# Attention beside a two-layer MLP: units of one head pair become whole batches of four head pairs

### What does this kernel compute?

```python
# r, k, v, w: (4 batches, 8 heads, 768 tokens, 48), fp32; u: (8, 48)
for t in range(S):                          # gated linear attention
    cur = einsum('bhd,bhe->bhde', u[None] * kt, vt)
    y[:, :, t] = einsum('bhd,bhde->bhe', rt, state + cur)
    state = wt[:, :, :, None] * state + einsum('bhd,bhe->bhde', kt, vt)
x = y as (3072 tokens, 384)
h = x @ w_in                                # 384 -> 2048
x = (h * clip(h + 3, 0, 6) / 6) @ w_out     # -> 384
xn = x / sqrt(mean(x * x) + 1e-6) * rms_g
g = xn @ w_gate                             # 384 -> 1536
out = (silu(g) * (xn @ w_val)) @ w_out2     # -> 384
```

### What does the change do?

A group is now a whole batch: four head pairs at once. Scan, product with r and product with k are one VectorE instruction each for 4 pairs; the reciprocal stays one per pair. Scores are eight matmuls per group, each on the 48 partitions of one head (row tiles), the two heads into two banks. Outputs come out transposed: value or state is the loaded operand, padded to 64 columns for the values, and the two heads go to partitions 0 to 63 and 64 to 127 of one bank (column tiles). The transposes of y are gone; the rows of the fourth pair are carried by six small DMAs per group into the gaps of xs, and the rows of w_in are reordered on the host to suit. The bonus is no longer a product with v on GpSimd: ScalarE writes it on the diagonal of att, and VectorE copies the masked scores over it. Keys are transposed undecayed and the state is decayed after the sum. Pass e+1 begins its first up product before the last down product of pass e, and evicts the old pass inside it. The stage of units alone is two groups, and most pieces of the weights are split in pass 0, low parts half by VectorE. The loops over passes are unrolled.

The diff, cut to the new code (removed lines are those of the kernel above):

```diff
...
+        def score_banks(g):
+            return ps_o[0:2] if g == 1 else ps_s
+        def key_bank(g):
+            return ps_h[g] if g < 2 else ps_c
+        def sum_bank(g):
+            return ps_s[1] if g == 0 else ps_s[0]
+        def y_bank(g):
+            return ps_o[2] if g == 0 else ps_c
...
+        def slot(g):
+            return g % 2
+        def batch(g):
+            return g % B
+        def is_first(g):
+            return g < B
+        def has_state(g):
+            return g < GROUPS - B
+        STATE_INCS = 3
+        def state_taken(eng, g):
+            need(eng, s_state, STATE_INCS * (min(g, GROUPS - B - 1) + 1))
+        def keys_taken(eng, s, g):
+            need(eng, s, min(g, GROUPS - B - 1) + 1)
...
+        def cycles(c):
+            steps = {0: [(INV2, c * B - 1)]}
+            for b in range(B):
+                for phase in (MEET, SUMS, INV1, INV2):
+                    steps.setdefault(4 * b + 1 + phase, []).append((phase, c * B + b))
+            return steps
+        half_a = {0: [(SUMS, 0)], 1: [(INV1, 0)], 2: [(INV2, 0)], 3: [(MEET, 1)], 4: [(SUMS, 1)], 5: [(INV1, 1)],
+                  6: [(INV2, 1)], 7: [(MEET, 2)], 8: [(SUMS, 2)], 9: [(INV1, 2)], 10: [(INV2, 2)],
+                  12: [(MEET, 3)], 13: [(SUMS, 3)], 14: [(INV1, 3)]}
...
+        def landed(eng, sems, g, dmas, pads=0):
+            eng.wait_ge(sems[slot(g)], 16 * dmas * (g // 2 + 1) + 16 * pads)
         block = ctx.enter_context(nc.Block())
...
+            def move_y3(g, par):
+                sp.wait_ge(s_x1lo, 2 * (g + 1))
+                cols = slice(batch(g) * C, (batch(g) + 1) * C)
+                for j in range(2):
+                    for k in range(KT):
+                        rows = slice(HI2 * j + D, HI2 * (j + 1))
+                        sp.dma_start(xs[rows, par, :, k, cols].bitcast(F32), y3[HI2 * j + GAP * k:HI2 * j + GAP * (k + 1), :, :].bitcast(F32)).then_inc(s_x1mv, 16)
...
+            def run1(e, steps, par):
+                for s in range(NF1):
+                    for phase, g in steps.get(s, ()):
+                        if phase == INV2 and g + 4 < GROUPS:
+                            load_dec(g + 4)
+                            load_rk(g + 4)
+                    for phase, g in steps.get(s, ()):
+                        if phase == MEET:
+                            if s == 1:
+                                store_x2(e - 1)
+                            move_y3(g, par)
+                        if phase == SUMS:
+                            if g + 2 < GROUPS:
+                                load_val(g + 2)
+                            if g + 4 < GROUPS:
+                                load_rkn(g + 4)
+            for g in range(2):
...
+                load_rk(g)
+                sp.dma_start(rkt[D:HI2, g, :, :, :], padT[:, PAIRS * C1:]).then_inc(ldR[g], 16)
+            sp.dma_start(rms_s[:, :], rms_g).then_inc(ldG, 16)
+            for g in (2, 3):
+                load_dec(g)
+                load_rk(g)
+                load_rkn(g)
+                move_y3(g - 2, 0)
+            load_val(2)
+            load_val(3)
...
+            def fill_bonus(g, part):
+                q = slot(g)
+                if part == 0:
+                    act.wait_ge(s_bonus, g + 1)
+                    need(act, p_y, g - 1)
                 for j in range(2):
...
+            def copy_keys(g):
+                act.wait_ge(p_kt, g + 1)
+                act.activation(kiT[:, :, :], key_bank(g)[:, 0:PAIRS * DP].rearrange("p (a d) -> p a d", a=PAIRS),
+                               ACT.Copy).then_inc(s_kiT, 1)
+            def x1_hi(g, par):
+                b = batch(g)
+                act.wait_ge(p_y, g + 1)
+                need(act, s_x1mv, MOVE_INCS * g)
+                act.activation(y3[:, 0, :], y_bank(g)[:, KT * C:], ACT.Copy).then_inc(s_x1hi, 1)
                 act.activation(x_par(par, 0)[:, :, b * C:(b + 1) * C],
+                               y_bank(g)[:, 0:KT * C].rearrange("p (k t) -> p k t", k=KT), ACT.Copy).then_inc(s_x1hi, 1)
...
+            def attention(phase, g, par):
+                if phase == MEET:
+                    x1_hi(g, par)
+                if phase == SUMS and has_state(g + 1):
+                    copy_keys(g + 1)
+                if phase in (INV1, INV2) and g + 2 < GROUPS:
+                    fill_bonus(g + 2, phase - INV1)
+            def run1(e, steps, par, norm=None):
+                for f in range(NF1):
+                    up_gate(e, f)
+                    if f == 0:
+                        x2_out(e - 1)
+                    g_hi(e, f)
+                    for phase, g in steps.get(f, ()):
+                        attention(phase, g, par)
+                    if norm:
+                        for n in range(*span2[f]):
                             weights_used(act, n)
...
+                fill_bonus(0, part)
+            copy_keys(0)
+            for part in range(2):
+                fill_bonus(1, part)
+            x1_hi(0, 0)
+            copy_keys(1)
+            for n in range(2, 2 * AHEAD):
+                split_hi(n)
+            x1_hi(1, 0)
+            for f in range(NF1):
+                up_gate(0, f)
+                for phase, g in half_a.get(f, ()):
+                    if (phase, g) not in ((SUMS, 0), (MEET, 1)):
+                        attention(phase, g, 0)
+                g_hi(0, f)
+                if f + AHEAD < NF1:
+                    split_hi(2 * (f + AHEAD))
+                    split_hi(2 * (f + AHEAD) + 1)
...
+            def prep_scan(g):
+                q = slot(g)
+                landed(dve, ldD, g, 2, 1)
+                need(dve, s_ki, g - 1)
+                state_taken(dve, g - 2)
+                dve.tensor_tensor_scan(*(t.rearrange("p a t -> p (a t)") for t in (cum[0:DP, q, :, :], dec[0:DP, q, :, :],
+                                                                                  first1[0:DP, :, :])), 1.0,
                                        ALU.mult, ALU.add).then_inc(s_cum, 1)
...
+            def prep_r(g):
+                q = slot(g)
+                landed(dve, ldR, g, 2, 1)
+                dve.wait_ge(s_cum, g + 1)
+                need(dve, p_y, g - 1)
+                dve.tensor_tensor(rd[0:DP, q, :, :], rkt[0:DP, q, 0, :, :], cum[0:DP, q, :, 0:C], ALU.mult).then_inc(s_rd, 1)
...
+            def prep_inv(g, part):
+                q = slot(g)
+                if part == 0:
+                    dve.wait_ge(s_cum, g + 1)
+                    need(dve, p_sc, g - 1)
+                    keys_taken(dve, p_kt, g - 2)
+                for p in range(2 * part, 2 * part + 2):
+                    dve.reciprocal(ki[0:DP, q, p, :], cum[0:DP, q, p, 1:C1]).then_inc(s_inv, 1)
+            def prep_k(g):
+                q = slot(g)
+                dve.wait_ge(s_inv, PAIRS * (g + 1))
+                dve.tensor_tensor(ki[0:DP, q, :, :], rkt[0:DP, q, 1, :, :], ki[0:DP, q, :, :], ALU.mult).then_inc(s_ki, 1)
+            def mask_scores(g):
+                dve.wait_ge(p_sc, g + 1)
+                dve.wait_ge(s_fill, H * (g + 1))
+                for j in range(2):
+                    dve.copy_predicated(att[:, slot(g), j, :, :],
+                                        mask[:, :].bitcast(I32).unsqueeze(1).broadcast_to([P, PAIRS, C]),
+                                        score_banks(g)[j][:, :].rearrange("p (a t) -> p a t", a=PAIRS)).then_inc(s_mask, 1)
+            def update_state(g):
+                n, q, b = g, slot(g), batch(g)
+                dve.wait_ge(p_st, n + 1)
+                units = slice(b * PAIRS, (b + 1) * PAIRS)
+                sums = sum_bank(g)[:, 0:PAIRS * W2].rearrange("p (a d) -> p a d", a=PAIRS)
                 for j in range(2):
                     rows, cols = slice(HI2 * j, HI2 * j + D), slice(j * D, (j + 1) * D)
...
+            def sum_bonus(g):
                 dve.wait_ge(s_rku, g + 1)
+                need(dve, s_fill, H * (g - 1))
+                dve.tensor_reduce(bonus[:, slot(g), :], rkn[:, slot(g), 0, :].rearrange("p (h d) -> p h d", h=H),
                                   AX_X, ALU.add).then_inc(s_bonus, 1)
...
+            def x1_lo(g, par):
+                b, n = batch(g), g
+                dve.wait_ge(s_x1hi, 2 * n + 2)
+                dve.tensor_tensor(y3[:, 1, :], y_bank(g)[:, KT * C:], y3[:, 0, :].bitcast(F32), ALU.subtract).then_inc(s_x1lo, 1)
                 dve.tensor_tensor(x_par(par, 1)[:, :, b * C:(b + 1) * C],
+                                  y_bank(g)[:, 0:KT * C].rearrange("p (k t) -> p k t", k=KT),
                                   x_par(par, 0, F32)[:, :, b * C:(b + 1) * C], ALU.subtract).then_inc(s_x1lo, 1)
...
+            def attention(phase, g, par):
+                nxt, prep = g + 1, g + 2
+                if phase == MEET:
+                    x1_lo(g, par)
+                    if nxt < GROUPS:
+                        mask_scores(nxt)
+                if phase == SUMS:
+                    if has_state(g):
```

(257 more changed lines are left out.)

449 lines of the change are left out of this document (116 added, 333 removed).

### What does the profiler show before the change?

The page is one execution under the profiler, slowest core; times in us unless marked ns, Lnnn a source line. Parts: engine busy times, 40 slices in busy tenths (PEclk is TensorE's granted clock), DMA queues, the critical chain, the costliest instruction groups (busy, mean ns, idle before and its releaser), DMA issues.

```text
span 1050.5 us, 15044 instructions
## 1 busy us (share of the span) xinstructions
PE 1017.2 (97%) x5100; PEld 851.5 (81%) x5100; DVE 609.0 (58%) x1121; ACT 410.9 (39%) x913; POOL 303.4 (29%) x335
## 2 busy tenths in 40 slices
PE   4879999999999999999999899999999999999998
PEld 4779998888888888888888688888888888888887
DVE  7776977666665766666559646437337346345332
ACT  4454555444443544444364521322312322312222
POOL 5574544433444444344333400100100101101000
PEclk9999999999999999999999999999999999999999
DMA  8543232212211221220042300100100000000000
GB/s 209 145 122 83 69 88 80 68 46 75 66 47 45 80 63 45 75 67 22 0 139 87 125 18 1 61 0 8 51 0 30 30 0 30 30 0 0 31 1 30
DMA packets 30674, 56.87 MB, mean 54 GB/s; under 512 B 2736, under 2 KB 21168, under 8 KB 30640
## 3 DMA queue, kind: packets, MB, share of 16 engines
q1 hardware_dynamic: 20848, 43.06, 14.7%
q10 hardware_dynamic: 9792, 13.37, 4.4%
HBM read 46.60 MB, written 9.83 MB: 54 GB/s over the span
## 4 chain that ended last, share of the span: by engine, by line
PE 82%; DVE 9%; issue 3%; ACT 3%; POOL 1%; DMA 1%; ACTq 0%; DVEq 0%; POOLq 0%; SPq 0%
PE bank L825 29%; PE bank L809 14%; PE bank L811 14%; PE bank L810 14%; PE bank L865 3%; PE bank L895 3%; DVE ki L538 2%; PE bank L886 2%; PE bank L891 1%; DVE cum L530 1%; DVE act_g L590 1%; DVE w_dn L597 1%; PE bank L904 1%; PE bank L872 1%; DVE state L559 1%
## 5 line engine op out<-in xcount | busy, mean ns | idle before, releaser
L825 PE MATMUL bank<-gs,w_dn 128*128 128x512 f32 (+1 forms) x1656 | 385.1, 378 | 2.4 <-POOL gs L721 2.4
L825 PEld LDWEIGHTS bank<-gs,w_dn 128*128 128x128 f32 x1656 | 290.0, 190 | 55.0 <-POOL gs L721 3.9
L809 PE MATMUL bank<-xs,w_up 128*128 (+2 forms) x603 | 236.1, 392 | 0.5 <-DVE act_g L590 0.5
L811 PE MATMUL bank<-xs,w_up 128*128 (+2 forms) x603 | 226.3, 375 | 0.0
L810 PE MATMUL bank<-xs,w_up 128*128 (+2 forms) x603 | 225.8, 374 | 0.0
L721 POOL TENSOR_TENSOR gs<-act_g,gs 128x512 fp32r<-128x512 f32 (+1 forms) x112 | 128.7, 1149 | 263.1 <-ACT gs L415 263.0
L672 DVE TENSOR_TENSOR act_u<-act_u,bank 128x512 f32<-128x512 f32 x72 | 49.5, 687 | 150.2 <-ACT act_u L481 150.2
L809 PEld LDWEIGHTS bank<-xs,w_up 128*128 128x128 f32 x603 | 114.4, 190 | 25.9 <-DVE act_g L590 1.5
L811 PEld LDWEIGHTS bank<-xs,w_up 128*128 128x128 f32 x603 | 113.9, 189 | 21.0
L810 PEld LDWEIGHTS bank<-xs,w_up 128*128 128x128 f32 x603 | 114.4, 190 | 19.3 <-issue 1.4
L407 ACT ACTIVATE act_u<-bank,half 128x512 f32<-128x512 f32 (+1 forms) x112 | 69.7, 623 | 126.8 <-PE bank L811 120.9
(11 more groups left out here) (75 smaller groups left out, 1234.3 us busy)
## 6 DMA issues: line engine op xcount, KB each, us to landing
inT<-in_wrkT SPq DMA_DIRECT2D x48, 288.0 KB, 4.9
inN<-in_vrkN SPq DMA_DIRECT2D x24, 576.0 KB, 4.2
raw<-in_w_out ACTq DMA_DIRECT2D x28, 192.0 KB, 2.4
x_dram<-xo SPq DMA_DIRECT2D x6, 768.0 KB, 3.3
x<-x_dram SPq DMA_DIRECT2D x6, 768.0 KB, 4.4
out<-xo SPq DMA_DIRECT2D x5, 768.0 KB, 3.3
raw<-in_w_in ACTq DMA_DIRECT2D x16, 192.0 KB, 3.6
raw<-in_w_gate ACTq DMA_DIRECT2D x12, 192.0 KB, 2.5
```

Source lines behind the costliest of these rows:

```text
L809: pe.matmul(dst, w_hi, x_hi, start=first, stop=False)
L811: last = pe.matmul(dst, w_lo, x_hi, start=False, stop=end)
L825: last = pe.matmul(ps_o[m][:, tok], w[:, wp, m * P:(m + 1) * P], gs[:, f % GRING, xp, tok], start=f == 0 and a == 0, stop=f == nf - 1 and ...
```

### How fast was the old version?

| | |
|---|---|
| measured, median of 3 | 1051.79 us (1051.7 to 1052.17) |
| profiled execution | 1052.23 us, span 1050.5 us |
| TensorE matmul busy | 1017.2 us, 97% |
| VectorE busy | 609.0 us, 58% |
| ScalarE busy | 410.9 us, 39% |
| GpSimd busy | 303.4 us, 29% |
| TensorE busy in 0 to 20, 20 to 40, 60 to 80 us | 8.14, 14.97, 16.13 us of 20 |
| TensorE busy in 300 to 400 us | 99.71 us of 100; VectorE 63.48 us |
| first matmuls of pass 0, pass 1, pass e=4 | 44.48, 100.59, 344.74 us |

### What happened to the run time?

Faster: a run takes 2.3% less time than it did.

The changed kernel takes 1027.3 us (1026.0 to 1028.4) against 1052.0 us of the kernel before, measured beside it: the ratio is 0.9765, 95% interval 0.9748 to 0.9782, so 24.6 us less. The profiled execution has a span of 1025.6 us.

The account below looks back on a forecast made before the run. The prediction took TensorE to bound the passes with attention and VectorE to bind pass 0. From 1052 us it took 24 us for attention, 8 us for front and pass 0, and 2 us for chaining: 1018 us, range 998 to 1042.

Parts of the forecast that it names:

- TensorE bounds the passes, so attention's time on it is what counts: MLP passes with attention: TensorE is busy 99.71 us of 100 and sets the time; VectorE has a third free.
- A batch costs 5.7 us before and 4.5 us after, 24 us less over 20 batches: Attention on TensorE: 1.2 us saved per group, about 24 us over the 20 groups beside passes 1 to 5.
- The heads overlap, but scores stay near 1.5 us because each loads 128 columns: Attention matmuls on TensorE: heads on disjoint array halves overlap in pairs; scores, loading 128 columns each, stay near 1.5 us.
- Values and states: Attention's value and state products per group on TensorE: pairs overlap, 0.9 us for each kind instead of 1.8 us unshared.
- Chaining finds 2 us: Boundaries between passes: starting the next pass early finds little to save, 2 us.
- TensorE hardly waits there: Boundaries of chained passes: the reason given for the small saving of 2 us.
- The front and pass 0 save 8 us together: Before and in pass 0: start moves from 44.48 to about 33 us, pass 0 takes more splitting; net 8 us saved.
- VectorE (its reciprocals and its share of the splits) will bind pass 0: Pass 0: VectorE binds, with two to four groups of 3.8 us of reciprocals and its share of the weight splits.
- The sum: Whole kernel: 1052 - 24 - 8 - 2 = 1018 us, range 998 to 1042 us.

### Why the forecast time held, and two of its terms did not

The main cause of the 24.6 us is that two matmuls of different heads now run at once on TensorE. With the same matmuls ordered so that neighbours use the same part of the array, and nothing else changed, the kernel took 1062.4 us, 35 us more than the changed kernel and 0.8% more than the one before. So the change without this overlap is a small loss. Against the gain stands pass 0, which grew from 56.1 to 81.3 us because the weight loads stood in one queue behind loads of the attention; with these weight loads alone moved to ScalarE's queue the kernel took 1008.6 us.

- **TensorE bounds the passes, so attention's time on it is what counts.** Right for the full passes. A pass of 512 tokens fell from 91.0 to 83.2 us, with TensorE without any gap: 83.20 us busy of the 83.20 us from 257.1 to 340.3 us. In pass 1, of 256 tokens, TensorE waited 3.5 us before the scores, each time until VectorE's product with the keys had ended.
- **A batch costs 5.7 us before and 4.5 us after, 24 us less over 20 batches.** The saving is about right, its terms are not. The forecast's own terms add up to 5.5 us before (4 times 1.32 us and 0.25 us), and the mean over pass 3 was 5.5 us; after the change it was 4.1 us. That is 1.4 us per batch, or 28 us over 20 batches where all goes as in pass 3.
- **The heads overlap, but scores stay near 1.5 us because each loads 128 columns.** Overlap right, the size wrong. Scores took 1.09 us per group against 1.64 us with all products of one head before those of the other. Whether it is the loads that overlap, or only the products, no run separates. Values and states came as forecast: 1.91 us for both, 0.9 us each forecast. The Trainium skill, in "TensorE: Matmul & The Clock Gate", "Packing small matmuls — row/col tiling", says that loads overlap running matmuls only for another group of rows, and gives 3.07 times for four row tiles of 512 columns; here two row tiles of 128 columns gave 1.64 / 1.09 = 1.5 times. The two column tiles share their rows, so by that sentence their loads would not overlap; they still gave 3.28 / 1.91 = 1.7 times.
- **Chaining finds 2 us.** About right for the full passes. With the chain undone the changed kernel took 1032.9 us, 5.5 us more. But 1.5 us of that lie in a stretch of 4 us with the granted clock at 0.56, and 1.8 us at the boundary of pass 1 and pass 2, with a wait of 1.5 us that the kernel before did not have there. The boundaries of the full passes gave 0.2 to 0.6 us each, as the reason "TensorE hardly waits there" had it.
- **The front and pass 0 save 8 us together.** Wrong, in size and sign. The front gave 6.7 us (37.8 us and not the 33 forecast; TensorE waited 5.1 us for the small DMAs that move rows of y, which leave the queue about 0.6 us apart), and pass 0 lost 25 us, so that pass 1 began 18.5 us later than before. The step that failed is "VectorE (its reciprocals and its share of the splits) will bind pass 0", priced so that a net gain was left. With all 16 low parts of pass 0 taken from VectorE and nothing else changed, the kernel gained only 2.6 us (1024.7 us), and 2.7 us (1005.9 us) when the weight loads had been moved as well. What bound pass 0 was the order of one queue. A piece of the weights, whose buffer had been free for 12 us, waited on SyncE until the load of rkn (the inputs of the bonus) ahead of it was let go by VectorE's attention, and four pieces then left at once. Moving these issues to ScalarE took 20 us off pass 0 (81.3 to 61.3 us). So VectorE had a part in it, through the loads that wait for its attention, which the forecast did not have. The 5 us by which the pass is still longer than before were not taken apart: without VectorE's splits it is 1.4 us shorter, and 9.5 us of waits for the low parts of w_up stay. The pass splits 28 of the 32 pieces of weights, where the one before had 16 behind it.
- **The sum.** From the start of pass 1 to the end, the span got 43.4 us shorter (949.9 to 906.5 us), where 26 us were forecast; up to the start of pass 1 it got 18.5 us longer, where 8 us less were forecast. The two errors, 17 us too little gain and 26 us too little loss, have opposite signs and leave 9 us. So 1018 us with a range of 998 to 1042 us held the 1027.3 us partly by luck: the overlap was forecast, the loss in pass 0 and a good part of the gain behind it were not.
- **Where the 43.4 us come from.** Added up from start to start over passes 1 to 5, attention's own matmuls took 31.6 us less. 4.4 us of them (four groups at 1.09 us) are the sums and keys of the last chunk, which the kernel before computed and nobody read, and which the forecast counted as kept in all 20 groups. The MLP's matmuls, the same in number, took some 12 us less when the earlier start of a chained pass is set aside, 2.3 us in a full pass (69.1 to 66.8 us in pass 3). Chaining accounts for part of that; another part is likely the number of returns from attention to the MLP. Nine down products right behind attention took 2.15 us (337.23 to 339.38 us in the kernel before), and uninterrupted 2.04 us (18 in 4.08 us, from 336.22 us in the kernel after), and a pass has 8 such returns in place of 31. Both the left-out sums and the returns are read from the traces and were not isolated by a run.

On moving DMA issues, the Trainium skill says in "DMA: Bandwidth & Descriptors", "Issuing engines are not separate DMA queues", that issuing from several engines only saves the sequencer's time for the issue, usually small. Here it was worth 18.7 us. The transfers themselves landed no faster: a piece of w_in landed 3.4 us after its issue in the median between 38 and 114 us, and 3.6 us when ScalarE issued it, with the DMA engines busy 41% of that time in the changed kernel. What was saved is the time in which an issue stood behind another issue's wait, and for that the engine that issues matters.

### What carries over to other kernels?

Two small matmuls on disjoint rows or columns of the array shared it here only when they stood next to each other in the program: alternate the tiles. A pair took 0.58 (column tiles) and 0.66 (row tiles) of the time of two. When loads of two streams are put into one queue, read for each load what the one ahead of it waits for; a load whose buffer is free still waits with it. Moving it to the queue of the engine that uses it gained 18.7 us here. When two changes act in different stages, compare the starts of the stages, since a total that comes out right can hide a large loss beside a larger gain. And count what a rewrite leaves out, such as the last chunk's sums here, apart from what it makes faster.

### What did the runs show of the hardware that was not expected?

- Score matmuls on 48 partitions, alternating between partitions 0 and 64, cost 0.068 us per record (1.09 us for 16), and in turn 0.10 us (1.64 us for 16), although each loads 128 columns.
- Gaps of TensorE can cost more than their own length. After a wait of 3.84 us an up product of 256 columns took 0.21 us from start to start, undisturbed 0.12 us, and the granted clock was 0.73 on average from 38 to 90 us, against 0.97 in pass 0 of the kernel before (44.5 to 100.6 us). Not every gap does it: after a wait of 1.46 us before the scores in pass 1 the clock stayed at 1.00 in the changed kernel (153.8 to 157.7 us), and was 0.56 in the same place, after a wait of the same length, in the kernel with the chain undone.
- Coming back from fp32 matmuls of the attention to the MLP costs 0.1 to 0.2 us each time, also where the profile shows no wait (nine down products 2.15 us behind the keys and 2.21 us behind the scores, 389.04 to 391.25 us, against 2.04 us).
